# Moving the score mask of the last two head pairs between GpSimd and VectorE in a routed top-k attention kernel

### What does this kernel compute?

```python
scores = q @ k.T / sqrt(64)                    # per head, 576 x 576
kth    = 32nd largest score of each row
attn   = exp(where(scores >= kth, scores, -1e9) - max)
attn   = attn / (attn.sum(-1) + 1e-9)
x      = (attn @ v)                            # rows of all heads side by side: 1152 x 512
expert = argmax(x @ w_gate)                    # capacity 288 rows for each expert
out    = gate * (relu(x_e @ w1[e]) @ w2[e])    # rows scattered back
```

### Which lines change?

Tiles 54 to 65 join tiles 66 to 71 on the `late_cut` way. The last three `push_down` products go from VectorE to GpSimd. The heads of pairs 4 and 5 are copied from PSUM by ScalarE and scaled by GpSimd, as those of pairs 0 to 3 were, and no longer by VectorE. VectorE's 18 late cuts are spread from pass 22 on.

```diff
-    CUT = ALL - 6
+    CUT = 3 * ENDING          # 54
-    SCALED = 4
+    SCALED = 6
...
             for m in range(GROUPS):                       # GpSimd
-                if m >= 8 and m % 3 == 2 and m // 3 - 2 < SCALED:
+                if m >= 8 and m % 3 == 2 and m // 3 - 2 < SCALED - 1:
                     scale_head(2 * (m // 3 - 2))
                 if m >= 9 and m % 3 == 0 and m // 3 - 3 < SCALED:
                     scale_head(2 * (m // 3 - 3) + 1)
+                if m >= GROUPS - 2:
+                    scale_head(2 * SCALED - 2 + m - GROUPS + 2)
                 if m > 0 and ends_check(m - 1):
                     pick(check_of(3 * m - 3))
-                if m < GROUPS - 1:
-                    push_down(3 * m)
-                    push_down(3 * m + 1)
-                due = ... min(4 * (m - ENDING) + 3 * ENDING - 9, CUT - 1)
+                push_down(3 * m)
+                push_down(3 * m + 1)
+                due = ... min(4 * (m - ENDING) + 3 * ENDING - 9, CUT)
...
             pick(CHECKS - 1)
-            for n in range(masked, CUT):
-                mask(n)
...
-            def push_down_last():
...
             def search_rest(m):                           # VectorE
                 for j in range(3):
+                    if m == GROUPS - 1 and j > 0:
+                        late_cut(CUT + 5 + j)
...
-                if m == GROUPS:
-                    push_down_last()
+                if m == GROUPS - 1:
+                    late_cut(CUT + 2)
+                    late_cut(CUT + 3)
                 if m > 0:
                     search_rest(m - 1)
                 if m == GROUPS:
                     recheck(CHECKS - 2, count_bad(CHECKS - 2))
+                    late_cut(CUT + 8)
                 if m < GROUPS:
                     mark_below(m)
+                if m == GROUPS - 2:
+                    late_cut(CUT)
+                    late_cut(CUT + 1)
+                if m == GROUPS - 1:
+                    late_cut(CUT + 4)
+                    late_cut(CUT + 5)
                 if m > 0 and ends_check(m - 1):
                     sum_picked(check_of(3 * m - 3))
                     find_bad(check_of(3 * m - 3))
+            late_cut(CUT + 9)
             normalise(PAIRS - 2, 0)
-            late_cut(CUT)
-            late_cut(CUT + 1)
+            late_cut(CUT + 10)
+            late_cut(CUT + 11)
+            recheck(CHECKS - 1, count_bad(CHECKS - 1))
+            late_cut(CUT + 12)
             normalise(PAIRS - 2, 1)
+            late_cut(CUT + 13)
             dve.wait_ge(consts_ready, 12)
             choose_experts(0)
-            late_cut(CUT + 2)
-            recheck(CHECKS - 1, count_bad(CHECKS - 1))
+            late_cut(CUT + 14)
             assign_slots(0)
-            late_cut(CUT + 3)
-            late_cut(CUT + 4)
-            late_cut(CUT + 5)
+            late_cut(CUT + 15)
+            late_cut(CUT + 16)
+            late_cut(CUT + 17)
             normalise(PAIRS - 1, 0)
             lift_lead()
-            dve.wait_ge(masked_ready, 2 * HELD)
+            dve.wait_ge(masked_ready, CUT)
```

More of the change, by code:

```diff
@@ L586, in _ @@
                     scale_head(2 * (m // 3 - 3) + 1)
+                if m >= GROUPS - 2:
+                    scale_head(2 * SCALED - 2 + m - GROUPS + 2)
                 if m > 0 and ends_check(m - 1):
                     pick(check_of(3 * m - 3))
-                if m < GROUPS - 1:
-                    push_down(3 * m)
-                    push_down(3 * m + 1)
-                due = 3 * (m - 3) if m <= ENDING + 1 else min(4 * (m - ENDING) + 3 * ENDING - 9, CUT - 1)
+                push_down(3 * m)
+                push_down(3 * m + 1)
+                due = 3 * (m - 3) if m <= ENDING + 1 else min(4 * (m - ENDING) + 3 * ENDING - 9, CUT)
                 if masked < due:
                     mask(masked)
-                if m < GROUPS - 1:
-                    push_down(3 * m + 2)
+                push_down(3 * m + 2)
                 for n in range(masked + 1, due):
```

### What did one profiled run look like?

How to read it: one execution, slowest core, us unless ns; L and a number is a source line. 1 busy time by engine, 2 the same in 40 slices (tenths; PEclk the granted TensorE clock), 3 DMA queues, 4 the chain that set the end, 5 groups by cost and what they waited for, 6 DMA issues and landing times.

```text
span 434.5 us, 8823 instructions
## 1 busy us (share of the span) xinstructions
PE 391.9 (90%) x2813; PEld 339.5 (78%) x2813; DVE 284.7 (66%) x1401; ACT 240.5 (55%) x436; POOL 238.0 (55%) x233
## 2 busy tenths in 40 slices
PE   7867978888799899898798999999999999999993
PEld 7534657676687687787687889979999999999692
DVE  4999999899999999999999966502121212122110
ACT  3534578887898889898689883133121212141330
POOL 4333499799899999999899815302020202020310
PEclk9956559999999999999999999999999999999997
DMA  5330330060150240332100107969999676688400
GB/s 122 76 79 0 110 100 2 0 177 5 24 158 2 56 125 3 114 110 75 27 2 2 28 2 274 399 232 272 401 353 351 225 259 231 245 278 262 157 23 22
DMA packets 56355, 58.46 MB, mean 135 GB/s; under 512 B 37102, under 2 KB 37102, under 8 KB 56304
## 3 DMA queue, kind: packets, MB, share of 16 engines
q1 hardware_dynamic: 52912, 52.81, 38.1%
q0 software_dynamic: 2176, 4.73, 2.9%
q10 hardware_dynamic: 1216, 0.30, 0.3%
HBM read 45.99 MB, written 13.92 MB: 138 GB/s over the span
## 4 chain that ended last, share of the span: by engine, by line
PE 42%; POOL 6%; issue 2%; ACT 1%; DVE 1%; POOLq 0%; DVEq 0%; ACTq 0%
PE ps_s L1005 16%; PE ps_s L1023 11%; PE ps_o L766 4%; PE ps_o L980 3%; POOL probs L542 3%; POOL rest L537 2%; PE ps_t L877 2%; PE ps_t L728 2%; PE ps_o L957 2%; PE ps_t L933 1%; PE ps_o L945 1%; ACT pT L1112 1%; DVE next L1300 0%; ACT probs L1094 0%; DVE left L1279 0%
## 5 line engine op out<-in xcount | busy, mean ns | idle before, releaser
L537 POOL TENSOR_TENSOR rest<-below,scores 128x576 f32<-128x576 f32 x69 | 96.0, 1409 | 34.0 <-DVE below L1319 34.0
L766 PE MATMUL ps_o<-v_aug,pT 128*128 128x128 f32 (+2 forms) x800 | 100.8, 275 | 0.0
L766 PEld LDWEIGHTS ps_o<-v_aug,pT 128*128 128x128 f32 (+1 forms) x800 | 94.0, 181 | 1.3 <-issue 1.3
L542 POOL TENSOR_TENSOR probs<-scores,probs 128x576 f32<-128x576 f32 x66 | 93.2, 1430 | 0.5 <-ACT probs L1088 0.5
L1220 ACT ACTIVATE scores<-ps_s 128x288 f32<-128x288 f32 x64 | 26.3, 410 | 99.9 <-PE ps_s L1005 99.9
L1254 DVE MAX8 cand<-scores 128x8 f32<-128x96 f32 x432 | 72.1, 241 | 2.1 <-ACT scores L1062 2.1
L728 PE MATMUL ps_t<-ident,probs 128*128 128x128 f32 x360 | 54.6, 283 | 19.9 <-ACT pT L1112 13.8
L728 PEld LDWEIGHTS ps_t<-ident,probs 128*128 128x128 f32 x360 | 39.3, 142 | 34.9 <-issue 19.6
L1005 PE MATMUL ps_s<-scores 128*128 128x188 f32 (+5 forms) x448 | 64.8, 302 | 0.0
L618 POOL DMA_INDIRECT out_dram<-yo,numbers x15 | 13.7, 916 | 92.4 <-DVE yo L1601 90.8
L1005 PEld LDWEIGHTS ps_s<-scores 128*128 128x128 f32 x448 | 62.8, 191 | 1.0 <-issue 0.7
(11 more groups left out here) (169 smaller groups left out, 403.1 us busy)
## 6 DMA issues: line engine op xcount, KB each, us to landing
w_sb<-in_moe_w_dram SPq DMA_DIRECT2D x9, 2048.0 KB, 9.9
scores<-in_moe_w_dram SPq DMA_DIRECT2D x7, 2048.0 KB, 10.4
dispatched<-empty SPq DMA_DIRECT2D x18, 257.0 KB, 3.4
scores<-dispatched SPq DMA_DIRECT2D x21, 192.8 KB, 3.4
out_dram<-empty SPq DMA_DIRECT2D x9, 256.0 KB, 2.8
q_nat<-in_q_dram SPq DMA_DIRECT2D x16, 128.0 KB, 2.3
v_aug<-in_v_dram SPq DMA_DIRECT2D x16, 128.0 KB, 2.3
k_nat<-in_k_dram SPq DMA_DIRECT2D x14, 128.0 KB, 2.3
```

The costliest lines, as they stand in the source:

```text
L537: nc.gpsimd.tensor_tensor(rest[:, n % 3, :], below[:, n % 3, :], score_tile(n), ALU.mult).then_inc(rest_ready, 1)
L542: nc.gpsimd.tensor_tensor(probs[:, n % PROBS, 0:S], score_tile(n), probs[:, n % PROBS, 0:S], ALU.subtract).then_inc(masked_ready, 1)
L766: last = nc.tensor.matmul(dst, lhs, v_aug[:, g % 2, c, h, 0:width], start=(c == 0), stop=(c == TT - 1))
```

### What were the times without the change?

| what | value |
|---|---|
| median of three runs | 438.29 us |
| the profiled execution | 436.23 us, span 434.5 us |
| mean granted TensorE clock | 0.951 of full |
| busy share PE, DVE, ACT, POOL | 90%, 66%, 55%, 55% |
| chain that ended last, by engine | PE 42%, POOL 6%, issue 2%, ACT 1%, DVE 1% |
| `mask` (L542 POOL) | x66, 93.2 us, mean 1430 ns |
| `push_down` (L537 POOL) | x69, 96.0 us, mean 1409 ns |

### What was predicted before the run?

VectorE and GpSimd bound the stage together; tile 58, 4 to 6 us later from cuts less head savings, less 1 us of slack, was taken as 4.5 us: 438.29 + 4.5 = 442.8 us, 8 in 10 within 438.6 to 446.2.

### What happened to the run time?

The edit cost 1.7% of the run time.

The changed kernel takes 444.28 us (median of 6 runs, 443.59 to 446.09) beside 437.83 us for the kernel before, timed again with it. The ratio is 1.0168 with a 95% interval of 1.0142 to 1.0195: slower, by about 7 us. The profiled execution took 445.39 us, with a span of 443.5 us, 9.0 us more than before. That is about 2 us more than the medians give: the profiled execution of before (436.23 us) is among the faster ones of its kernel, that of after among the slower, so readings from the two traces overstate the loss by that much.

The account below looks back on a forecast made before the run.

Parts of the forecast that it names:

- VectorE's cuts come late to TensorE: Attention stage, tile 58 on TensorE: it waits for its cut behind pass 23's marks on VectorE; 4.5 us added.
- VectorE is as full as GpSimd: Passes 22 and 23: VectorE at nine tenths, passes 10.9 us apart; both engines bound the stage and the change loads VectorE.
- The other side named: VectorE's passes shorten by a microsecond each without masks, cuts fit in, kernel ends about 436.5 us; faster given 0.15.
- tile 58 set the delay: TensorE idles only about 1 us from tile 58 on, so its delay, 4 to 6 us, reaches the end nearly whole.
- the same working: Tile 58's cut: pass 23's end at 242.86, cuts and head savings counted; tile at about 246 to 248, not 241.82.
- the 1 us of slack: TensorE from tile 58 to the attention's end: idle of about 1 us, taken off tile 58's delay.
- Five cuts: VectorE up to tile 58: its cut and four others, some beside GpSimd's products, add 4 to 7 us.
- The scaled head that GpSimd puts in front of a pick: GpSimd's own head, 0.73 us, stands before a pick VectorE waits for and gives some 0.4 us back.
- four head scalings taken off VectorE: VectorE on the way to tile 58: four scalings of about 0.4 us go away, 1.6 us saved.

### Why was the prediction right in direction and range, and what it mis-sized?

**The main cause.** The twelve new cuts went onto VectorE, which had no room, and TensorE ran dry waiting for them. The forecast, 4.5 us slower because VectorE's cuts come late to TensorE, was right in this mechanism. After the change TensorE waited 3.75 us for the cut of tile 54 and 2.22 us for that of tile 56, and transposed tile 56 at 244.33 us instead of 234.53, 9.80 us later; the stage behind the attention started 9.03 us later, and the profiled span grew by 9.0 us (the medians, 437.83 and 444.28 us, by 6.5). With the heads put back on VectorE (442.84 us), with TensorE kept busy during its first wait (442.87 us) and with the cuts of tiles 54 and 55 made earlier (442.02 us), tile 56 came at 242.03, 241.87 and 240.47 us, and the stage behind the attention began 35.19, 35.21 and 35.46 us after it. In the changed kernel that distance was 35.22 us, so in each of the three the stage behind came forward about as much as this tile. With the twelve cuts left out, those tiles unmasked, TensorE ran without a pause from 229 to 254 us.

**Place and amount.** Before, VectorE finished the bounding of its last pass at 238.40 us; in the changed kernel the cut of tile 56, which stands right behind that bounding, began at 243.48. About half of the 9.80 us is the place: a cut behind that bounding could end at 238.40 + 0.8 = 239.2 at best, 4.7 us after tile 56 had been transposed before. The other 5.1 us is the delay of VectorE up to there: 2.73 us for the first two cuts, 2.44 us of waiting for ScalarE's copy of a head, 1.07 us more for a pick and 0.35 us more for the threshold check's DMA, less 1.6 us for four head scalings that went away, which sums to 5.0. Making the cuts of tiles 54 to 63 earlier, with the same work, brought the ratio from 1.0168 to 1.0093 (441.25 us): place is nearly half of the loss. The other part stayed, as waits of 2.05, 0.95 and 3.09 us on later tiles, so the work itself holds VectorE up too.

**VectorE has no room.** The prediction's step that VectorE is as full as GpSimd, so that work moved to it delays TensorE, held. The chain of waits before ran through GpSimd for a stretch, which invites the opposite reading, but VectorE was busy for 9.78 of the 10 us from 230 to 240 us there. The other side named, that VectorE's passes would shorten once the masks were gone, did not come: with the masks and the twelve cuts both left out, VectorE's last two passes lasted 10.82 and 10.87 us, against 10.90 and 10.56 us before. That GpSimd's relief is worth nothing doesn't follow. In that run TensorE lost the pauses it made before and transposed tile 65 at 252.74 instead of 255.83 us; the cuts cost more than these 3 us. Whether the 3 us could reach the end of the kernel isn't shown.

**Which tile gates.** The prediction let tile 58 set the delay, and read its time before, 241.82 us, from a row that was in fact tile 59's. The tiles that gated were 54 and 56, earlier than it looked: it counted VectorE's delay up to the end of the last pass and missed that TensorE had wanted tile 54 at 229.45 us and tile 56 at 234.53 us, while their cuts stood behind the marks of one pass and the bounding of the next. Tile 58 came 10.4 us later, at 250.29 instead of 239.91 us, and not 4 to 6 us. With the right row the same working gives 6 to 8 us, or 5 to 7 less the 1 us of slack, nearer to what came: the misread row made the sum too small. That the time fell into the stated range (438.6 to 446.2 us) owes something to the range's width, for the added time was put at 4.5 us and is about 7.

**The sum.** Five cuts were put at 4 to 7 us; up to tile 58's they took 2.73 + 1.53 + 1.37 = 5.6 us. The scaled head that GpSimd puts in front of a pick was said to give 0.4 us back: the pick ended 0.56 us later (221.62 instead of 221.06 us), and VectorE, which came to it 0.52 us earlier, waited 1.39 us instead of 0.32. So some 0.5 us of the 1.6 us that four head scalings taken off VectorE were to give was lost again in that wait. Missing was a loop through three engines. TensorE's 3.75 us wait was followed by half the clock (0.50 granted from 233 to 247 us), so the transposes of tile 55 ended at 239.98 us. ScalarE copies those before it copies the second head of pair 5, in the order of its program, and VectorE, which waited for that head before it could go on to the cut of tile 56, stood for 2.44 us. Filling the wait with 70 matmuls of no use kept the clock at 1.00, brought the copy of that head forward by 2.9 us, removed VectorE's wait, and brought tile 56 forward by 2.46 us in the trace. The Trainium skill says in "TensorE: Matmul & The Clock Gate", "Part 1: The HAM clock gate", that the slow state is the default and activity releases it; the trace agrees, 0.50 after the idle wait and 1.00 where the wait was filled.

**The heads.** Moving them was not the main cause. Moved alone, in the kernel before, they gave a ratio of 1.0039 (1.0023 to 1.0055); put back on VectorE in the changed kernel they left 1.0149. Within the change they did harm by tying VectorE's next pass to a ScalarE copy: with them put back the 2.44 us wait was gone and tile 56 came 2.30 us sooner in the trace, though the intervals of the two ratios overlap.

### What carries over to other kernels?

Before moving work to an engine, look up when the consumer wanted each piece before the change, and compare that with where the piece will stand in the new engine's program; a piece that stands too late costs at once, whatever the sum of the work, and once the pieces stand early enough the sum shows up on later ones. A chain that runs through one engine doesn't show that its neighbour has room: two engines that hand work back and forth can both be full, and then relief of one that is paid for with work on the other can cost more than it gives. In an in-order engine, a wait put in for bookkeeping (here a scaled head's copy) also holds up everything urgent behind it.

### What did the runs show of the hardware?

A cut slows down beside GpSimd's products, and slows them. Two cuts took 2.73 us while GpSimd multiplied (1.37 us each), and 1.53 us while it was idle (0.77 us each); GpSimd's three products beside the first two cuts took 5.15 us (1.72 us each); with the twelve cuts left out, the same three products beside VectorE's one-input marks and maxima took 4.15 us (1.38 us each). GpSimd's timeline, in the changed kernel:

```profile
231.36 5.15 POOL L537 TENSOR_TENSOR rest<-below,scores 128x576 f32<-128x576 f32 x3
```

and without these cuts:

```profile
231.96 4.15 POOL L537 TENSOR_TENSOR rest<-below,scores 128x576 f32<-128x576 f32 x3
```

The Trainium skill says in "SBUF — State Buffer", "SBUF: two separate sides", that VectorE instructions with two SBUF inputs and GpSimd's instructions that read SBUF hold one port pair in turn, each for its whole length. The trace agrees in direction, both sides slowing, but not in full: three products and two cuts strictly one behind the other would take 4.15 + 1.53 = 5.68 us, and all five ended within 5.15 us.
